# TensorE's program written out instead of looped: the dense groups and 32 slots of the expert stage

## The diff under test

On TensorE alone, the body of the slot loop becomes a function. It is called with plain numbers for slots 2 to 33, written out one behind another, and the loop at run time begins at slot 34. The dense loop of four turns with two groups each becomes eight groups written out. No matmul, semaphore or tile is changed; the other engines' programs stay as they were.

```diff
-            with pe.Fori(2, before3 + 2) as s:
+            def slot_step(s):
                 slot_up(s)
                 slot_in(s + 1)
                 slot_down(s - 1)
                 slot_turn(s)
+
+            for s in range(2, N // P - 2):
+                slot_step(s)
+            with pe.Fori(N // P - 2, before3 + 2) as s:
+                slot_step(s)
...
-            with pe.Fori(0, GROUPS // 2) as g2:
-                for par in range(2):
-                    dense_group(2 * g2 + par, par, True)
+            for g in range(GROUPS - 1):
+                dense_group(g, g % 2, True)
             dense_group(GROUPS - 1, 0, False)
```

## The program it belongs to

```python
p_packed = sm_attn(p, k, v)              # 8 batches x 8 heads, 576 keys, 32 packs, width 64
x = sm_attn(q, p_packed, p_packed)       # becomes 4608 tokens x 512

for e in range(8):                       # top-1 of 8 experts by x @ w_gate
    mask = argmax(x @ w_gate) == e
    h = np.maximum(x[mask] @ w1[e], 0.0) # 512 -> 1024
    y[mask] = gate_w[mask, None] * (h @ w2[e])   # 1024 -> 512

r = np.maximum(y @ w_in, 0.0)            # 512 -> 2048
out = (s * (r * r) + b) @ w_out          # 2048 -> 512
```

## Where the time went without the edit

| what | value |
|---|---|
| time, three runs | 1501.36 us median (1495.28 to 1506.65) |
| profiled execution | 1514.13 us, its span 1512.5 us |
| TensorE matmul busy | 1418.0 us, 94% of the span, 9900 instructions |
| VectorE / ScalarE / GpSimd busy | 44% / 37% / 31% |
| granted TensorE clock, mean | 0.968 |
| chain that ended last | TensorE 87%, issue 2% |
| TensorE waits for issue at the slot products (L833) | 6.4 us, 9 times, longest 1.8 us |
| TensorE waits for issue at the dense products (L914) | 7.2 us, 3 times, longest 2.5 us |
| instruction queue q8 | 60 packets, 0.98 MB |

### One profiled run, no edit

How to read it: one execution, slowest core, us unless ns; L and a number is a source line. 1 busy time by engine, 2 the same in 40 slices (tenths; PEclk the granted TensorE clock), 3 DMA queues, 4 the chain that set the end, 5 groups by cost and what they waited for, 6 DMA issues and landing times.

```text
span 1512.5 us, 28700 instructions
## 1 busy us (share of the span) xinstructions
PE 1418.0 (94%) x9900; PEld 1211.0 (80%) x9901; DVE 663.5 (44%) x1251; ACT 552.5 (37%) x1141; POOL 474.8 (31%) x351
## 2 busy tenths in 40 slices
PE   6887589999999999997799999999999999999996
PEld 5665468888888888776699989999899989898995
DVE  3787831111111111114665555556555464646552
ACT  5566223333333333333233334343333343333331
POOL 0145576959569868603501010010101000010101
PEclk9898689999999999999899999999999999999998
DMA  9699354535345444444557465565656565565550
GB/s 289 176 302 283 101 156 157 154 117 158 140 160 153 159 160 139 180 147 150 172 162 240 156 206 189 185 212 174 218 160 232 164 203 189 189 212 184 191 185 28
DMA packets 81790, 269.74 MB, mean 178 GB/s; under 512 B 9136, under 2 KB 23472, under 8 KB 71472
## 3 DMA queue, kind: packets, MB, share of 16 engines
q1 hardware_dynamic: 61904, 211.61, 43.8%
q0 software_dynamic: 7104, 33.60, 5.9%
q10 hardware_dynamic: 12704, 23.41, 5.0%
HBM read 222.64 MB, written 45.94 MB: 178 GB/s over the span
## 4 chain that ended last, share of the span: by engine, by line
PE 87%; DVE 4%; DMA 3%; issue 2%; POOL 1%; ACT 1%; SPq 0%; ACTq 0%; DVEq 0%; POOLq 0%
PE psum L833 18%; PE psum L834 18%; PE psum L835 18%; PE psum L914 8%; PE psum L916 8%; PE psum L915 8%; PE psum L881 2%; PE psum L668 2%; DMA q_sb<-in_q_dram 2%; PE psum L905 1%; PE psum L842 1%; DMA k_sb<-in_k_dram 1%; PE psum L770 1%; DVE s_r_r L1642 1%; PE psum L729 1%
## 5 line engine op out<-in xcount | busy, mean ns | idle before, releaser
L914 PE MATMUL psum<-y_combinations,w_in_pairs 128*128 128x256 f32 x1008 | 286.2, 284 | 19.1 <-issue 7.2
L916 PE MATMUL psum<-y_combinations,w_in_pairs 128*128 128x256 f32 x1008 | 285.2, 283 | 0.0
L915 PE MATMUL psum<-y_combinations,w_in_pairs 128*128 128x256 f32 x1008 | 285.0, 283 | 0.0
L643 POOL DMA_INDIRECT out_dram<-weights_raw,out_row_of_y x36 | 34.8, 965 | 719.9 <-ACT weights_raw L1238 711.6
L833 PE MATMUL psum<-weights_split,gT 128*128 128x512 f32 x576 | 230.7, 401 | 0.0
L834 PE MATMUL psum<-weights_split,gT 128*128 128x512 f32 x576 | 227.5, 395 | 0.0
L835 PE MATMUL psum<-weights_split,gT 128*128 128x512 f32 x576 | 226.8, 394 | 0.0
L914 PEld LDWEIGHTS psum<-y_combinations,w_in_pairs 128*128 128x128 f32 x1008 | 192.8, 191 | 27.2 <-issue 9.7
L915 PEld LDWEIGHTS psum<-y_combinations,w_in_pairs 128*128 128x128 f32 x1008 | 193.1, 192 | 5.6
L916 PEld LDWEIGHTS psum<-y_combinations,w_in_pairs 128*128 128x128 f32 x1008 | 193.2, 192 | 0.0
L532 POOL TENSOR_TENSOR weights_split<-weights_raw,one 128x1024 fp32r<-128x1024 f32 x64 | 122.5, 1914 | 167.2 <-PE psum L835 147.2
(11 more groups left out here) (228 smaller groups left out, 2164.2 us busy)
## 6 DMA issues: line engine op xcount, KB each, us to landing
w_in_pairs<-w_in_combinations SPq DMA_DIRECT2D x72, 1280.0 KB, 6.0
w_in_pairs<-w_in_combinations SPq DMA_DIRECT2D x72, 512.0 KB, 4.1
weights_raw<-in_moe_w_dram SPq DMA_DIRECT2D x64, 512.0 KB, 3.9
w_in_combinations<-w_in_combinations_sb POOLq DMA_DIRECT2D x8, 1792.0 KB, 6.7
y_sorted<-y_slot ACTq DMA_DIRECT2D x39, 256.5 KB, 3.4
x_slot<-x_by_expert ACTq DMA_DIRECT2D x38, 257.0 KB, 2.8
k_sb<-in_k_dram SPq DMA_DIRECT2D x16, 576.0 KB, 7.1
q_sb<-in_q_dram SPq DMA_DIRECT2D x16, 576.0 KB, 9.4
```

The costliest lines, as they stand in the source:

```text
L643: nc.gpsimd.indirect_dma_start(out, bass.IndirectOffsetOnAxis(ap=out_row[:, t:t + 1], axis=0), osb(i), None).then_inc(out_done, 16)
L914: nc.tensor.matmul(dst, ring[:, slot, a_, 0, k_, :], ops[:, 0, b_, k_, :], start=opens, stop=False, skip_group_check=not first_)
L915: nc.tensor.matmul(dst, ring[:, slot, a_, 0, k_, :], ops[:, 1, b_, k_, :], start=False, stop=False, skip_group_check=not first_)
L916: done_ = nc.tensor.matmul(dst, ring[:, slot, a_, 1, k_, :], ops[:, 0, b_, k_, :], start=False, stop=closes, skip_group_check=not first_)
```

## Expected

The prediction took TensorE, busy for 94% of the span, to bound the kernel. From 1501.4 us it took about 4 us net for the dense groups and 1.5 us for the expert stage: about 1496 us, range 1488 to 1503 us.

## Measured

The kernel now needs 1.0% less time.

The changed kernel took 1486.72 us (median of 20 runs, 1476.37 to 1501.19) against 1504.76 us for the kernel before in the same sessions (20 runs, 1495.28 to 1512.88). The ratio is 0.9896, with a 95% interval of 0.9875 to 0.9917: 15.6 us of 1504.8, between 12.5 and 18.8 us. Faster by over 1%, which the ratio is by a hair, had been given a chance of 0.07.

A forecast was written before the change was run, and what follows sets the result against it.

The forecast's parts named there:

- only the turns matter in the dense stage: Dense groups: nothing to win away from a loop's turn, as TensorE was busy all 165 us between two turns.
- The size of a turn: Three dense turns: issue waits of 2.48, 2.52 and 2.18 us, up to 7.2 us, plus some 1.6 us of lower clock.
- half of it would be given back: Dense turns: ScalarE and VectorE still turn, at TensorE's 2.5 us each, returning 1.5 us per turn, 4.5 us in all.
- each written-out slot might wait 0.5 us for code behind the weight loads: Expert stage, strongest way to slower: 0.5 us exposed in 32 slots, 16 us, giving 1513 us; slower by over 1%: 0.06.
- The slot loop's 4.0 us: Expert stage: 1.5 us won from nine issue waits at the slot products summing to 6.4 us, part outside the loop.

## Review

### Why the prediction had the direction right and the size too small

**What the gain is.** The main cause is that TensorE no longer stands at the three turns of the dense loop. From pair to pair the turns cost 9.5 us in one trace of the kernel before and 12.6 us in another, 11.0 us in the mean; in all three traces with the dense groups written out the two pairs at each of these places took 21.31 us and TensorE didn't stop. Writing out 32 slots, which leaves the last four in the loop, adds 4.0 us: 442.7 us from slot 2 to slot 37 in a loop, 438.7 us written out. Together that is 15.1 us, and 15.6 us were measured (12.5 to 18.8 us). The forecast had 5.5 us. Of the 9.6 us that it lacked, 4.5 us are a loss on the other engines that never came, 2.5 us the slots, 2.3 us the size of a dense turn, and 0.3 us rounding.

**That only the turns matter in the dense stage** was right. The 21 pairs behind the last turn took 223.32 and 223.36 us in the traces before and after.

**The size of a turn** was too small. The forecast took the three gaps of 7.2 us and one stretch at lower clock of 1.6 us, 8.8 us, from one trace. The gaps were steady (7.2 us again in the second trace), but the granted clock fell behind one turn in the first trace and behind all three in the second (to half of full speed for 3.4 us, a mean of 0.84 over 11 us behind the first of them), and a fall cost about 1.6 us (the pair behind the first turn took 12.57 us instead of 10.92 us). One trace shows whether the clock fell that time, not how often it does.

**That half of it would be given back** was wrong, and it is the step that failed. The forecast reckoned that ScalarE and VectorE, which keep their loops and turn just after TensorE, would need 2.5 us each as TensorE did, so that 4.5 us would return as waits on them. In the kernel after, ScalarE and VectorE still turn, and their branch instructions took 0.04 to 0.06 us, as they had in the trace before (the view of the loop's line: instruction, count, shortest/median/longest ns, first and last start; q is an engine's sequencer):

```profile
L1274 ACTq COMPARE_BRANCH  x4: 40/45/54, 872.2 to 1386.7; - x4
L1682 DVEq COMPARE_BRANCH  x4: 50/56/63, 873.0 to 1387.5; - x4
```

With TensorE's turn gone, ScalarE's first work of the new turn starts 0.09 us after its last instruction started, and VectorE's starts as its last copies end. A turn is not dear in itself. TensorE's one-slot body lost 4.0 us in 32 turns, and most of those turns lost nothing. When that loop was given a body of 16 slots, the one turn that was left cost a gap of 4.56 us, 2.0 us of it waiting for the branch and the rest for the next slot's numbers; the dense loop with a body of four groups instead of two had a gap of 2.44 us. ScalarE's and VectorE's dense bodies have 254 and 274 instructions in the trace, TensorE's about 2320. So a turn is dear where the body is long, and doubling a long body doesn't make it dearer.

**What TensorE waits for at such a turn is its code.** The branch itself is in the trace, on TensorE's sequencer, which runs ahead of the products. The branches of the kernel before, of its slot loop and of its dense loop (each loop's last branch, the shortest, isn't taken):

```profile
L895 PEldq COMPARE_BRANCH  x36: 76/208/225, 226.6 to 669.5; - x36
L999 PEldq COMPARE_BRANCH  x4: 83/5529/5721, 892.6 to 1416.7; - x4
```

A taken branch took 0.21 us in the short loop and 5.4 to 5.7 us in the dense one. The sequencer came to the dense branch 3.5 us before TensorE ran out of work, and TensorE stood for the rest. The DMA queues of the kernel before over 440 us of its slot loop (packets, MB, share of 16 engines); q8, which brings TensorE's code, doesn't appear at all:

```profile
q1 hardware_dynamic: 20395, 35.15, 24.7%
q10 hardware_dynamic: 10080, 18.41, 13.6%
q0 software_dynamic: 1152, 14.68, 8.1%
q14 instruction: 2, 0.02, 0.0%
```

The same view of the kernel after, over 380 us of its written-out slots:

```profile
q8 instruction: 20, 0.33, 0.3%
```

In that stretch the short body is not fetched again, and written out it is fetched at one packet of 16 KB in 19 us, which TensorE doesn't feel: it was busy for 431.60 of 431.84 us there. The forecast had feared here that each written-out slot might wait 0.5 us for code behind the weight loads; none does. At a dense turn of the kernel before, two packets start within half a microsecond, 1.3 to 1.6 us into the branch, which ends 4.1 us behind the first of them. The Trainium skill, in "Runtime: NRT & Kernel Launch", section "Instruction fetch mechanics", says that TensorE's instruction memory holds 2048 instructions and is filled in blocks of 16 KiB, that fetching ahead goes in straight order, and that a taken branch whose target isn't in the current window of two blocks forces a fetch of the target before execution goes on. The trace agrees on the blocks and on the stop: 16 KB packets, none in the short loop, and a stop at the long loop's turns. It doesn't bear out a window of only two blocks, 512 instructions, for TensorE: the body of the loop in the attention stage has 693 instructions in the trace, and its taken branches took 0.21 to 0.24 us with no packet on q8 from 70 to 130 us. It fits the 2048: one slot is 181 instructions, and the dense body about 2320 from one branch to the next, 2112 of them the matmuls and weight loads of two groups of eight pairs.

**How dear a turn is also hangs on where the code lies.** With the dense loop unchanged and 32 slots written out ahead of it, its three turns cost 3.4 us instead of 11.0 us; with one slot written out ahead of it, 4.3 us. The second differs from the kernel before only in where the dense loop's code lies, so the place sets the price. The dense branches of these two kernels:

```profile
L1004 PEldq COMPARE_BRANCH  x4: 83/3910/4323, 870.5 to 1388.4; - x4
L1003 PEldq COMPARE_BRANCH  x4: 83/3838/4127, 876.5 to 1395.3; - x4
```

Instruction packets that started within the half microsecond in which the fetch at the first dense turn began (packets, MB, share of 16 engines), in the kernel before and with one slot written out:

```profile
q8 instruction: 2, 0.03, 48.2%
q8 instruction: 1, 0.02, 11.9%
```

These shares are 1.9 us for each of the two packets and 1.0 us for the single one. The sequencer reached the first dense branch 3.5 us before TensorE ran out of work in both kernels, and the fetch began 1.6 to 1.7 us into the branch in both. What differs is behind that: with two packets at once the branch ended 4.1 us after the first began, with one packet 2.3 us. At the seven dense turns of all traces that had two packets at once TensorE stood for 2.2 to 2.6 us, at the six that had one for 0.5 to 1.1 us. Why one place asks for two packets and another for one stays open.

The price of the place also explains why the two halves of the change don't add up: alone, the slots brought 11.6 us and the dense groups 12.6 us, both at once 15.6 us. Most of what the slots brought alone was the cheaper dense turns, which the other half takes away anyway.

**The slot loop's 4.0 us** had been put at 1.5 us, a share of the 6.4 us of issue waits at the slot products, guessed without looking where they stood. Those within the loop are 0.3 to 1.1 us each and stand before single slots, 5, 10, 15, 25, 29 and 34 in one trace, where a slot takes 13.1 to 13.9 us instead of 12.5 us; the turns to the other slots cost nothing. The trace shows what is different there. Each slot reads two numbers from tables into registers. TensorE's read of the second one (L849) before slot 5 and before slot 6 of the kernel before, and before slot 5 of the kernel after:

```profile
L849 PEldq TENSOR_LOAD <-weight_offset x1: 932/932/932, 253.7 to 253.7; - x1
L849 PEldq TENSOR_LOAD <-weight_offset x1: 304/304/304, 266.0 to 266.0; - x1
L849 PEldq TENSOR_LOAD <-weight_offset x1: 1076/1076/1076, 246.1 to 246.1; - x1
```

The first number takes 1.23 us instead of 0.30 us before slot 5, and 1.10 us in the kernel after. Written out, the reads are as slow at slots 5, 15 and 29. But in the loop they begin 2.6 us before the slot's first product is due, behind the branch and its register work, and written out 3.1 us before; from there to the product it takes 3.2 us in both. The loop loses 0.66 us and the written-out form 0.13 us. Within the body of 16 slots, where no branch stands ahead either, slots 5, 10 and 25 take the normal time, though its reads before slot 5 took 0.93 and 1.00 us. Why the reads are slow at these slots stays open; ScalarE's reads at the same moments are slow as well, 0.7 to 1.0 us instead of 0.3 us.

**The first five dense pairs** took 75.65 us in the first trace before and 62.47 us after, 13 us that are not in the sum. There VectorE shares its time with GpSimd, which still splits weights. VectorE's two steps on each result in the kernel before, over 723 to 729 us and over the quiet 905 to 1070 us (count, busy us, mean ns, idle us):

```profile
L1645 DVE SCALAR_TENSOR_TENSOR gT<-s_r_r,b_col,gT 128x512 fp32r<-128x512 f32 x2 | 5.2, 2614 | 0.0
L1642 DVE SCALAR_TENSOR_TENSOR s_r_r<-r_relu,s_col 128x512 f32<-128x512 f32 x1 | 2.4, 2376 | 0.0
...
L1642 DVE SCALAR_TENSOR_TENSOR s_r_r<-r_relu,s_col 128x512 f32<-128x512 f32 x31 | 23.2, 748 | 0.6
L1645 DVE SCALAR_TENSOR_TENSOR gT<-s_r_r,b_col,gT 128x512 fp32r<-128x512 f32 x30 | 22.5, 751 | 0.7
```

An operation of 0.75 us takes 2.4 to 2.6 us beside GpSimd's splits, and TensorE stands up to 3.4 us for it. The Trainium skill, "SBUF — State Buffer", section "SBUF: two separate sides", describes a port pair that VectorE, when it has two inputs in SBUF, and a GpSimd instruction that reads SBUF hold in turn, each for a whole instruction; the trace agrees, as GpSimd's splits take 1.9 to 2.7 us each there. How often they meet may hang on the phase in which the stage begins; no run tested that. The unchanged kernel before took 64.96 us there in a second trace, so much of the 13 us is chance. With all slots written out three traces had 62.4 to 62.5 us, and five with all or most slots in a loop 64.8 to 75.7 us, so the change may bring a few microseconds here. The number of such operations of VectorE that took over 1.5 us goes with it: 3 in each of the three with 62.4 to 62.5 us, 3 with 64.8, 4 with 65.0, 6 with 68.2, 7 with 73.9 and 8 with 75.7 us. The times leave about 0.5 us for it, with 3 us of uncertainty either way. That part stays open.

### What to carry to other kernels

Before writing a loop out, look at how long its branch instruction takes in the trace and whether the instruction queue moves there. TensorE's branch took 0.2 us for bodies of 181 and 693 instructions, and 3.7 to 5.8 us for bodies of over two thousand; TensorE stood for 0.5 to 4.6 us at each such turn, and the clock may fall behind it. Look at each engine by itself, since one engine's dear turn says nothing of the others': ScalarE and VectorE turned the same dense groups for 0.06 us or less. Traces of the same program differ by several microseconds in stages with colliding engines, so compare stage by stage and take a second trace before giving a difference to the change.

### What the runs showed of the hardware that was not expected

- TensorE's taken branch took 0.21 us in a loop of 181 instructions and 5.4 to 5.8 us in one of about 2320, where code was fetched.
- The same loop, moved by the code ahead of it, lost 9.5 to 12.6 us, 4.3 us or 3.4 us at the same three turns. Two packets of code at once took 1.9 us each and the branch 5.4 to 5.8 us; one alone took 1.0 us and the branch 3.7 to 4.3 us.
- TensorE's two reads of a number from a table ahead of a slot took 0.3 us each at most slots, and 0.9 to 1.8 us each before slots 5, 10, 15, 25, 29 and 34 of the kernel before.
- With 32 slots written out 20 instruction packets moved in 380 us of them, none in the loop, and TensorE's idle time over 431.84 us of the slots was 0.24 us.
- A gap of 2.5 us can be followed by a lower granted clock, a mean of 0.84 over the next 11 us, or not: one of three turns in one trace, three of three in another; with four groups in the body, a gap of 2.44 us was not. Behind the six shorter gaps, up to 1.1 us, it didn't fall.
